# Attention's output made token-major on TensorE, its stages gathered into one group per pair of heads, and weights loaded into the place of their low halves

### Which function is being tuned?

```python
# q, k, v, f_logit: (4, 8, 768, 48); x: (4, 768, 384)
f = 1.0 / (1.0 + np.exp(-f_logit))
for t in range(S):
    state = f[:, :, t, :, None] * state + np.einsum('bhd,bhe->bhde', k[:, :, t], v[:, :, t])
    y[:, :, t] = np.einsum('bhd,bhde->bhe', q[:, :, t], state)
x = y.transpose(0, 2, 1, 3).reshape(B, S, H * D)
xn = (x - mu) / np.sqrt(var + 1e-06) * g_ln
x = x + np.maximum(xn @ w_ch1, 0.0) @ w_ch2                # block 1, 384 -> 1536 -> 384
h = np.maximum(x.transpose(0, 2, 1) @ w_tok1, 0.0) @ w_tok2   # token mixing
u = x + h.transpose(0, 2, 1)
return u + np.maximum(u @ m_ch1, 0.0) @ m_ch2              # block 2
```

### Which lines change?

The product now keeps the scores (and, for the part from the state, the queries of both heads together, against a block-diagonal state of 96 columns) stationary and moves the values, so that tokens come out along partitions; the transposes of the tile stage and a copy by ScalarE fall away, and the state is written in two instructions, one per head, into a buffer that GpSimd zeroes once. From the third half batch on, one group of stages (sums of the item before, product of the one before that, score and keys of this) stands between the up and the down projection of one step, every two or three steps. VectorE's decay, reciprocal and key scaling stand ahead of the up projection of other steps. The staging buffers are gone: a weight lands where its low half is computed in place. In the diff, width and chunk count of an item have become functions of the item; such lines are left out.

```diff
-def attention_stages(n):
+def early_stages(u):
     out = []
-    for m in range(n * PAIRS, (n + 1) * PAIRS):
-        first = m == n * PAIRS
-        out += [("keys", m), ("score", m)]
-        out += [] if first else [("product", m - 1)]
-        out += [("state", m)]
-        out += [] if first else [("tile", m - 1)]
-    return out + [("product", m), ("tile", m)]
+    for m in range(u * PAIRS, (u + 1) * PAIRS):
+        out += [("score", m), ("keys", m), ("gate", m + 2), ("decay", m + 2), ("invert", m + 2)]
+        out += [("product", m - 1)] if m % PAIRS else []
+        out += [("sums", m), ("keyed", m + 2)]
+        if u == 0:
+            out.append(("weight", m))
+    return out + [("product", m)]
+def opening_stages():
+    out = []
+    for m in range(2):
+        out += [("gate", m), ("decay", m), ("invert", m), ("keyed", m)]
+    return out + early_stages(0)
+def group(m):
+    out = []
+    if 2 * PAIRS <= m - 1 < ITEMS:
+        out.append(("sums", m - 1))
+    if 2 * PAIRS <= m - 2 < ITEMS:
+        out.append(("product", m - 2))
+    if m < ITEMS:
+        out += [("score", m), ("keys", m)]
+    return out
+GROUPS_AT = [6, 8, 10, 12, 14, 17] + list(range(20, 20 + 3 * (ITEMS - 2 * PAIRS - 4), 3))
 def stage_plan():
-    plan = {}
-    for n in range(1, HALVES):
-        begin = 0 if n == 1 else 12 * (n - 1) - 6
-        steps = range(begin, 12 * (n - 1) + 6)
-        stages = attention_stages(n)
-        for i, s in enumerate(steps):
-            plan.setdefault(s, []).extend(stages[len(stages) * i // len(steps):len(stages) * (i + 1) // len(steps)])
-    return plan
-PLAN = stage_plan()
-STATS_AT, NORM_AT, INPUT_AT, INPUT2_AT = 5, 6, 7, 6
+    first, then = {}, {0: [], 1: [("weight", KD + 1)], 3: [("weight", KD + 2)]}
+    stages = early_stages(1)
+    for s in range(6):
+        then.setdefault(s, []).extend(stages[len(stages) * s // 6:len(stages) * (s + 1) // 6])
+    for i, s in enumerate(GROUPS_AT):
+        m = 2 * PAIRS + i
+        then.setdefault(s, []).extend(group(m))
+        if m + 2 < ITEMS:
+            gap = GROUPS_AT[i + 1] - s
+            then[s].append(("gate", m + 2))
+            first.setdefault(s + 1, []).append(("decay", m + 2))
+            first.setdefault(s + gap - 1, []).append(("invert", m + 2))
+            first.setdefault(s + gap, []).append(("keyed", m + 2))
+    return first, then
+PLAN_FIRST, PLAN = stage_plan()
...
-        stage = sb("stage", [P, 2, FF])
...
-            state = sb("state", [ROWS, PAIRS, NC - 1, D], scope=scope)
-            y_t = sb("y_t", [ROWS, 2, HT], scope=scope)
+            state = sb("state", [ROWS, PAIRS, NC - 1, PW], scope=scope)
...
             def load_weight(r, g):
-                if r or g >= 2:
-                    sy.wait_ge(s_wlo, n_w(r, g - 2))
-                engine.dma_start(wstage(g), wpiece(g)[0]).then_inc(s_stage[g % 2], 16)
+                if g in (2 * KD, 2 * KD + 1):
+                    if r:
+                        sy.wait_ge(s_gx, 2 * B * PAIRS)
+                    else:
+                        sy.wait_ge(s_x, ITEMS)
+                if 2 * KD + 2 <= g < 3 * KD + 2:
+                    sy.wait_ge(s_up, n_t(r, NU * NF - 1))
+                if g >= 3 * KD + 2:
+                    sy.wait_ge(s_acc, n_res(r, NU - 1))
+                engine.dma_start(wpiece(g)[3], wpiece(g)[0]).then_inc(s_raw[g], 16)
...
             load_item(1)
             load_weight(0, 0)
+            load_item(2)
             load_weight(0, 1)
-            load_item(2)
             load_item(3)
             load_weight(0, 2)
...
-            for dst, value in ((least[:, :], DECAY_MIN), (half[:, :], -0.5), (worst[:, :], 0.0)):
+            for dst, value in ((least[:, :], DECAY_MIN), (half[:, :], -0.5), (worst[:, :], 0.0),
+                               (state[:, :, :, :], 0.0)):
                 engine.memset(dst, value).then_inc(s_ones)
...
-                    if what[0] == "product":
+                    if what == "product":
+                        dst = x[:, b, c:c + chunks, p * PW:(p + 1) * PW]
                         ac.wait_ge(s_y, m + 1)
-                        if m >= 2:
-                            ac.wait_ge(s_y_tok, m - 1)
-                        engine.activation(y_t[:, m % 2, :], ring[0][0:ROWS, 0:HT], ACT.Copy).then_inc(s_y_t)
-                    if what[0] == "tile":
-                        src = ring[2][:, 0:HC * P].rearrange("p (c h w) -> p c h w", c=HC, h=2)[:, :, :, 0:D]
-                        dst = x[:, b, h * HC:(h + 1) * HC, p * PW:(p + 1) * PW].rearrange("p c (h w) -> p c h w", h=2)
-                        ac.wait_ge(s_y_tok, m + 1)
-                        engine.activation(dst, src, ACT.Copy).then_inc(s_x)
+                        engine.activation(dst, ring[1][:, 0:chunks * PW].rearrange("p (c e) -> p c e", c=chunks),
+                                          ACT.Copy).then_inc(s_x)
...
+            def sums_and_states(m):
+                b, c0, _, p, i = item(m)
+                n, pb, done = ends(m), ring[0], n_sums(m - 1) if m else 0
                 ve.wait_ge(s_kv, m + 1)
                 if m:
-                    ve.wait_ge(s_state, m)
-                if h == 0:
-                    last = engine.tensor_copy(sums[:, 0, :], pb[0:ROWS, 0:D])
+                    ve.wait_ge(s_state, 2 * m)
+                if c0 == 0:
+                    engine.tensor_copy(sums[:, 0, :], pb[0:ROWS, 0:D]).then_inc(s_sums)
+                    done += 1
                 else:
-                    last = engine.tensor_tensor(sums[:, 0, :], pb[0:ROWS, 0:D], state[:, p, HC - 1, :], ALU.add)
-                for c in range(1, chunks):
-                    last.then_inc(s_sums)
-                    ve.wait_ge(s_sums, (m // (2 * PAIRS)) * PAIRS * (2 * HC - 1)
-                               + (h * PAIRS * HC + p * chunks) + c)
-                    last = engine.scalar_tensor_tensor(
-                        sums[:, c, :], sums[:, c - 1, :], fs[:, i, c * CH - 1:c * CH],
-                        pb[0:ROWS, c * D:(c + 1) * D], ALU.mult, ALU.add)
-                last.then_inc(s_sums)
+                    for j, (lo, hi) in enumerate(HEADS):
+                        engine.tensor_tensor(sums[lo:hi, 0, :], pb[lo:hi, 0:D], state[lo:hi, p, c0 - 1, j * D:(j + 1) * D],
+                                             ALU.add).then_inc(s_sums)
+                    done += 2
+                for c in range(1, n):
+                    ve.wait_ge(s_sums, done)
+                    engine.scalar_tensor_tensor(sums[:, c, :], sums[:, c - 1, :], fs[:, i, c * CH - 1:c * CH],
+                                                pb[0:ROWS, c * D:(c + 1) * D], ALU.mult, ALU.add).then_inc(s_sums)
+                    done += 1
                 ve.wait_ge(s_sums, n_sums(m))
-                if m >= 2 * PAIRS or h:
+                if m >= PAIRS:
                     ve.wait_ge(s_y, m - PAIRS + 1)
-                ends = fs[:, i, CH - 1:chunks * CH:CH].unsqueeze(2).broadcast_to([ROWS, chunks, D])
-                engine.tensor_tensor(state[:, p, g0:g0 + chunks, :], sums[:, 0:chunks, :], ends, ALU.mult).then_inc(s_state)
+                for j, (lo, hi) in enumerate(HEADS):
+                    last = fs[lo:hi, i, CH - 1:n * CH:CH].unsqueeze(2).broadcast_to([D, n, D])
+                    engine.tensor_tensor(state[lo:hi, p, c0:c0 + n, j * D:(j + 1) * D], sums[lo:hi, 0:n, :], last,
+                                         ALU.mult).then_inc(s_state)
...
+                for what, m in at:
+                    b, c0, chunks, p, i = item(m)
+                    if what == "sums" and (n := ends(m)):
+                        te.wait_ge(s_k_tok, m + 1)
+                        te.wait_ge(s_kqv[i], 48 * (m // LR + 1))
+                        te.wait_ge(s_masked, 2 * (m + 1))
+                        for c in range(n):
+                            for j, rows in enumerate((slice(0, ROW_B), slice(ROW_B, ROWS))):
+                                t = engine.matmul(ring[0][rows, c * D:(c + 1) * D], k_tok[:, m % 2, c, rows],
+                                                  vs[:, i, c, j * D:(j + 1) * D], start=True, stop=True)
+                        t.then_inc(s_kv)
+                    if what == "product":
+                        te.wait_ge(s_masked, 2 * (m + 1))
+                        te.wait_ge(s_k_tok, BEFORE[what, m]["keys"])
+                        te.wait_ge(s_x, m)
+                        if c0 or chunks > 1:
+                            te.wait_ge(s_state, 2 * (m + 1))
+                        for c in range(chunks):
+                            inter = c0 + c > 0
+                            for j in range(2):
+                                cols = slice(c * PW + j * D, c * PW + (j + 1) * D)
+                                t = engine.matmul(ring[1][:, cols], scores[:, (2 * m + j) % AR, c, :],
+                                                  vs[:, i, c, j * D:(j + 1) * D], start=c == 0 and j == 0,
```

(160 more changed lines are left out.)

373 lines of the change are left out of this document (181 added, 192 removed).

### What did one profiled run look like?

How to read it: one execution, slowest core, us unless ns; L and a number is a source line. 1 busy time by engine, 2 the same in 40 slices (tenths; PEclk the granted TensorE clock), 3 DMA queues, 4 the chain that set the end, 5 groups by cost and what they waited for, 6 DMA issues and landing times.

```text
span 862.3 us, 13068 instructions
## 1 busy us (share of the span) xinstructions
PE 804.1 (93%) x5472; PEld 759.8 (88%) x5472; DVE 421.9 (49%) x872; ACT 207.6 (24%) x415; POOL 40.1 (5%) x48
## 2 busy tenths in 40 slices
PE   1759999999999999999999989999999999999996
PEld 1648899898898888989899979899999999999996
DVE  6949775765757657665243575322223222222221
ACT  2313232222222222222222451121212122121210
POOL 1101110100001000000000000000000000000000
PEclk9759999999999999999999999999999999999999
DMA  7441212122121221130001130000000000000000
GB/s 202 152 119 54 73 32 63 32 63 62 32 64 32 63 63 32 42 126 1 1 1 50 56 116 1 1 1 28 1 28 21 7 29 1 29 1 28 0 29 31
DMA packets 34257, 38.01 MB, mean 44 GB/s; under 512 B 15248, under 2 KB 33168, under 8 KB 34192
## 3 DMA queue, kind: packets, MB, share of 16 engines
q1 hardware_dynamic: 34192, 37.11, 14.2%
HBM read 32.38 MB, written 4.72 MB: 43 GB/s over the span
## 4 chain that ended last, share of the span: by engine, by line
PE 86%; DVE 5%; issue 3%; DMA 2%; ACT 2%; SPq 1%; POOL 0%; DVEq 0%; POOLq 0%
PE bank L932 13%; PE bank L917 12%; PE bank L919 12%; PE bank L918 12%; PE bank L934 11%; PE bank L933 11%; PE bank L858 2%; PE bank L865 2%; PE bank L837 2%; PE bank L905 2%; PE bank L874 1%; DVE w_lo L551 1%; PE bank L848 1%; DMA fs<-in_f_t 1%; DVE inv L567 1%
## 5 line engine op out<-in xcount | busy, mean ns | idle before, releaser
L669 DVE SCALAR_TENSOR_TENSOR hid_lo<-bank,hid_hi 128x384 fp32r<-128x384 f32 x192 | 106.7, 556 | 329.3 <-ACT hid_hi L465 329.2
L465 ACT ACTIVATE hid_hi<-bank 128x384 fp32r<-128x384 f32 x192 | 94.3, 491 | 446.1 <-PE bank L919 446.1
L932 PE MATMUL bank<-w_hi,hid_hi 128*128 128x384 f32 x576 | 200.2, 348 | 0.0
L917 PE MATMUL bank<-act_hi,w_hi 128*128 128x384 f32 x576 | 197.6, 343 | 2.5 <-DVE act_lo L661 1.4
L919 PE MATMUL bank<-act_hi,w_lo 128*128 128x384 f32 x576 | 194.0, 337 | 0.0
L918 PE MATMUL bank<-act_lo,w_hi 128*128 128x384 f32 x576 | 193.4, 336 | 0.0
L934 PE MATMUL bank<-w_hi,hid_lo 128*128 128x384 f32 x576 | 192.8, 335 | 0.0
L933 PE MATMUL bank<-w_lo,hid_hi 128*128 128x384 f32 x576 | 192.7, 335 | 0.0
L932 PEld LDWEIGHTS bank<-w_hi,hid_hi 128*128 128x128 f32 x576 | 108.1, 188 | 6.4 <-issue 3.1
L917 PEld LDWEIGHTS bank<-act_hi,w_hi 128*128 128x128 f32 x576 | 109.0, 189 | 3.1 <-DVE act_lo L661 1.7
L918 PEld LDWEIGHTS bank<-act_lo,w_hi 128*128 128x128 f32 x576 | 109.2, 190 | 0.0
(11 more groups left out here) (65 smaller groups left out, 632.1 us busy)
## 6 DMA issues: line engine op xcount, KB each, us to landing
fs<-in_f_t SPq DMA_DIRECT2D x32, 168.0 KB, 2.5
ks<-in_k_t SPq DMA_DIRECT2D x32, 168.0 KB, 2.6
qs<-in_q_t SPq DMA_DIRECT2D x32, 168.0 KB, 2.9
vs<-in_v_n SPq DMA_DIRECT2D x32, 144.0 KB, 3.2
stage<-in_w_ch SPq DMA_DIRECT2D x6, 768.0 KB, 4.9
stage<-in_m_ch SPq DMA_DIRECT2D x6, 768.0 KB, 4.4
out<-o_sb SPq DMA_DIRECT2D x24, 192.0 KB, 2.0
stage<-in_w_tok SPq DMA_DIRECT2D x2, 768.0 KB, 7.4
```

Of the source, the lines that this page charges most:

```text
L465: engine.activation(hid_hi[:, t % HID, :], src[:, 0:HT], ACT.Relu).then_inc(s_hid_hi)
L669: engine.scalar_tensor_tensor(hid_lo[:, t % HID, :], src, 0.0, hid_hi[:, t % HID, :].bitcast(F32), ALU.max, ALU.subtract).then_inc(s_hid)
L917: engine.matmul(pb[:, 0:HT], w1_hi[:, k, cols], hi, start=k == 0, stop=False)
L932: engine.matmul(dst, hid_hi[:, i, cols], w2_hi[:, f, :], start=f == 0, stop=False)
```

### How long did it take before?

| | |
|---|---|
| runs | 862.94 us (862.87 to 863.96) |
| profiled execution | 864.13 us, span 862.3 us, mean granted clock 0.98 |
| TensorE matmul (PE) | busy 804.1 us, 93%, 5472 instructions |
| VectorE (DVE) / ScalarE (ACT) / GpSimd (POOL) | busy 421.9 / 207.6 / 40.1 us |
| stretch 0 to 60 us | PE busy 28.3 us, DVE 44.7 us |
| stretch 120 to 400 us | PE busy 272.8 of 280 us, DVE 183.5 us |
| DVE hid_lo, x192 | mean 556 ns |
| ACT hid_hi, x192 | mean 491 ns |
| DVE reciprocal of one chunk, x96 | mean 920 ns |

### What did the forecast say?

TensorE was taken to bound block 1, busy 272.8 of 280 us from 120 to 400 us. From 862.9 us, 31 saved on items, 13 added for waits and weights and 5 saved at the start gave 840 us, range 826 to 852.

### What happened to the run time?

Run time went up by 1.5%.

The changed kernel took 876.48 us (median of four runs, 874.87 to 877.57) against 862.9 us; the ratio is 1.0154, 95% interval 1.0138 to 1.0170. It is slower by 13.6 us where 23 us less was forecast.

What follows compares the result with a forecast made beforehand.

Steps and rivals of the forecast that it cites:

- the sum: Whole kernel: 862.9 us, less 31 for 28 items, plus 13 for waits and weights, less 5 at the start, gives 840 us.
- 1.1 us saved each: Block 1, TensorE, per item: product, transposes and visits together save 1.1 us, times 28 items, 31 us.
- The place of the bound: Block 1, 120 to 400 us: TensorE bounds, busy 272.8 of 280 us; work leaving its queue shortens the time without new waits.
- The product, 0.45 us less per item: TensorE's product: half the state instructions go, about 0.35 us; score instructions with 48 columns moving, wider stationary, only 0.1 us less.
- The transposes, 0.27 us: Block 1, TensorE, per item: the three tile transposes go, saving 0.27 us.
- two visits, 0.4 us: Per item, one group replaces three stage visits, each costing some 0.2 us at entry and first projection matmul; saves 0.4 us.
- The score's wait on the sums, 12 us: In a group, the score waits until VectorE, after hid_hi and hid_lo, reads the sums: 0.5 us in 24 groups, 12 us.
- The strongest way to slower: VectorE late to sums in every group, behind key scaling and reciprocal too: TensorE stands about 2 us in 24 groups, 876 us.
- The start, 5 us earlier: Start: third item's gate input issued before the second weight removes a 4.0 us wait; block 1 begins about 5 us earlier.
- The later fetch of weights, 1 us: Mixing stage: its weights, fetched later, may cost 1 us.

### Why was the prediction wrong?

The forecast was 840 us and the kernel took 876.5 us, 13.6 us slower than before. Two steps of the prediction failed, and each was undone by itself. The main cause of the loss is the first half batch of block 1, whose redrawn plan was not in the sum: it grew from 64.4 to 81.7 us, because TensorE issues an item's sums and, directly behind, the next item's score, which must wait until VectorE has read the sums, while weight splits, scans and reciprocals stand ahead of that reading in VectorE's queue. Moving the second four items back to the old slots, with the two splits behind the stages, took the kernel from 876.5 to 863.7 us. The second is the new product with full-width stationaries, which was forecast as a gain: it kept the later half batches from giving back what the sum promised. Cutting its stationaries into column halves, with nothing else changed, took 876.5 to 861.7 us. With both the kernel took 850.1 us, so the two add.

Stretches of TensorE's timeline in us: up to block 1's first input; the first half batch; six half batches, up to the eighth's last input; the rest. Each row is one profiled execution, the time is the median of all.

| kernel | start | first | six | rest | time |
|---|---|---|---|---|---|
| before | 53.5 | 64.4 | 326.5 | 418.0 | 862.9 |
| changed | 52.8 | 81.7 | 320.7 | 417.7 | 876.5 |
| changed, the two splits behind the stages | 52.9 | 74.4 | 320.8 | 416.0 | 870.1 |
| changed, old slots and splits behind | 53.6 | 71.9 | 320.8 | 418.3 | 863.7 |
| changed, product in halves | 51.7 | 81.4 | 311.3 | 416.4 | 861.7 |
| changed, old slots and halves | 52.0 | 68.6 | 311.3 | 417.5 | 850.1 |
| before, new product at full width | 56.0 | 69.2 | 322.3 | 416.3 | 867.8 |
| before, new product in halves | 54.3 | 65.2 | 312.3 | 416.2 | 849.8 |

The order acts in the first half batch and the width mainly in the six behind it. Spread over these stretches (an estimate: six items in the first and 22 in the six, at 1.1 us saved each, and 0.5 us of wait in 24 groups), the miss of some 33 us is about 23 in the first half batch, 7 in the six, 4 at the start and -1 in the rest.

1. *The place of the bound.* That TensorE bounds block 1 from 120 to 400 us was right: it is busy 277.2 of 280 us there after the change. But the sum was drawn from that stretch alone and multiplied by 28 items. Four of these run in the first six steps, whose plan the change had also redrawn, and there the engines' order decides. TensorE's idle time in that half batch grew from 5.8 to 16.6 us, 10.9 of the 17.3 us. Of the rest about 5 us is the clock: 51 of the 189 projection matmuls start 0.32 us apart, as at the lower of the two levels, where 16 did before, and the others 0.17. Of the five slow stretches one stands at the unit's start, as before, and four behind waits of 2.0 to 4.1 us. Some 1.5 us is left, in which the slower product must lie.

2. *The product, 0.45 us less per item.* This was the term with the wrong sign. Half the instructions for the state's part were counted as half the time, and the wider stationary as nearly free. Measured, an instruction with the scores stationary at 128 columns and 48 moving takes 0.116 us where the old one with 64 or 48 stationary and 128 moving took 0.067; one for the state takes 0.13 instead of 0.071. The old instructions used one side of the array's columns per head, the new ones the whole width. An item's product went from 1.37 to 2.02 us in the changed kernel. Put alone into the kernel before, the new product takes 1.70 us, and that kernel was 4.5 us slower (867.8 against 863.3 us), transposes already saved. Even so its six later half batches gained 4.2 us, as the transposes, a visit and the waits for ScalarE's copy were gone; it lost at the start and in the first half batch. So the full width did not make the steady part slower than before, it made the gain small. The columns are loaded just as often in halves as in full width, so it is not their number: with halves, 16 instructions on the scores start within 0.50 us, 0.031 each, and the product takes 1.18 us between projections. That neighbours on different columns overlap is the reading that this pace supports.

   The Trainium skill, TensorE: Matmul & The Clock Gate, section LDWEIGHTS, gives a weight load as its column count over 1.2 in ns, whatever the rows: 107 ns for 128 columns. The 0.116 us per full-width instruction comes near it. TensorEngine Tiling (Array Packing) of the Trainium skill, Key Properties, says that tiles load and multiply in parallel and that a change of the tiling mode drains the engine. The halves' 0.031 us agrees with the first; the second fits the 2.02 us of the full-width product between two tiled stages against 1.70 us between full-width projections, but no run here changed the mode alone.

3. *The transposes, 0.27 us, and two visits, 0.4 us, saved per item.* The instructions are gone, and the half batches behind the first gained: 320.7 us instead of 326.5 for six of them. That is 5.8 us where the steady terms, with the product and the wait, were to bring about 0.6 us in each of 22 items, 13 us. What the visits gave was not measured alone. All that the group, the later loading and VectorE's new order brought the six, on top of the new product, is 1.5 us at full width (322.3 to 320.8) and 1.0 in halves (312.3 to 311.3, with the wait of the next point in it). The 2.02 against 1.70 us shows that the product's price is not a constant but depends on which stages it meets.

4. *The score's wait on the sums, 12 us.* The wait exists as it was described, at almost that size, but hardly in the changed kernel: from 135 to 450 us no such wait is seen there, as the slow product covers it. Where the product is in halves it stands in the profile, 11.0 us in 22 groups; and in the one group of the changed kernel that has sums and a score but no product between them, TensorE waits 1.7 us, behind a reciprocal, a key scaling and hid_lo. The strongest way to slower named this wait at 2 us in every group, and gave 876 us; that the time met it was luck, since in the steady groups the wait was nil.

5. *The start, 5 us earlier.* The third item's gate input came sooner, and VectorE's second wait for it fell from 4.0 to 1.1 us. Block 1's input began only 0.7 us earlier: VectorE works through without a break there, from 15.0 to 47.9 us (18.0 to 48.1 before), and an item now costs it 8.5 us instead of 7.7 between one score mask and the next (30.88 to 39.36 us against 24.80 to 32.54). Of the 0.74 us more, 0.33 is the state in two instructions of 0.64 us together in place of one of 0.31.

6. *The later fetch of weights, 1 us.* The rest of the kernel, from the eighth half batch's input to the end, took 417.7 us against 418.0: it cost nothing.

What stays open: with the old slots the first half batch still took 71.9 us against 64.4. With the product in halves as well it took 68.6, so about 3 us are the full width; in the kernel before with the halves alone it took 65.2. What the 3.4 us between these two are, in the rest of the change, was not taken apart. These stretches are of single executions.

### What carries over to other kernels?

Count small matmuls by the start-to-start pace of the same shape of stationary, and look whether neighbours use different parts of the array: half as many instructions that each take the whole array can be slower, and cutting them into column halves is a one-line trial. When a plan is redrawn, read each stretch of it apart, above all a short crowded one at the start: ask, for each stage that waits on another engine, what stands ahead in that engine's queue. A wait that a slow stage covers comes out when the stage is made fast, so its price belongs to the next change and not to this one. Cut the timeline of every run at the same marks: a total that moved by 4 us can be a gain in one stretch and a loss in two others.

### What did the runs show of the hardware?

- Twice as many matmuls with half the stationary columns each were faster: 1.18 against 1.70 us for the same product between projections (24 instructions on the scores and 8 on the state, against 12 and 4).
- The same full-width product took 2.02 us between stages with narrow stationaries and 1.70 us between projections of 128 rows and 128 columns.
- In the changed kernel's first half batch each of four waits of 2 to 4 us on TensorE was followed by a stretch at the pace of the lower clock: behind the one of 2.8 us the granted clock is 0.52 from 110 to 116 us, with projection matmuls 0.32 us apart instead of 0.17.
- The mean granted clock of a stretch can miss a slow one: from 57 to 62 us it is shown as 1.00 in the changed kernel, while the projection matmuls start 0.32 us apart.
